# Reordered queues in a recurrent-memory, expert-attention and mixer kernel: first scores and exponents, GpSimd's tiles, and the attention's copies and outputs

**Profiler page.** One profiled execution on the slowest core, in us unless ns is written; L12 is line 12 of the kernel. 1 busy time (PEld: TensorE's weight loads), 2 busy tenths in 40 slices (PEclk: granted clock), 3 DMA queues, 4 the chain that ended last, 5 costly groups with the idle time before them and its releaser, 6 DMA issues.

```text
span 347.7 us, 7554 instructions
## 1 busy us (share of the span) xinstructions
PE 339.3 (98%) x2900; PEld 301.9 (87%) x2900; DVE 195.6 (56%) x450; ACT 167.1 (48%) x380; POOL 66.1 (19%) x93
## 2 busy tenths in 40 slices
PE   8999999999899999999999999999999999999996
PEld 3788888898789889888889998889989899998986
DVE  7799999867986877878864355311214121141213
ACT  8566778566677775765764465412111121111210
POOL 3665444140111120000024444110000000000000
PEclk9999999999999999999999999999999999999999
DMA  6788636100311510220003424000002000020002
GB/s 168 215 264 248 209 108 150 48 0 2 90 48 46 138 47 2 66 73 1 2 2 90 130 60 128 4 2 0 0 2 75 2 0 0 2 75 2 0 0 75
DMA packets 12322, 22.38 MB, mean 64 GB/s; under 512 B 1408, under 2 KB 8672, under 8 KB 12288
## 3 DMA queue, kind: packets, MB, share of 16 engines
q1 hardware_dynamic: 12288, 21.92, 22.3%
HBM read 17.59 MB, written 1.97 MB: 56 GB/s over the span
## 4 chain that ended last, share of the span: by engine, by line
PE 84%; DVE 9%; issue 3%; ACT 3%; DVEq 0%; POOL 0%; ACTq 0%; POOLq 0%
PE psS L1738 18%; PE psB L1434 18%; PE psBcell L1434 14%; PE psS L1434 8%; PE psBcell L1657 3%; PE psBcell L1640 3%; PE psS L1461 3%; PE psB L1657 2%; PE psBcell L1488 2%; PE psB L1640 2%; PE psB L1579 2%; PE psBcell L1479 1%; DVE qs L1195 1%; PE psS L1541 1%; PE psB L1510 1%
## 5 line engine op out<-in xcount | busy, mean ns | idle before, releaser
L1738 PE MATMUL psS<-w_ch_hi,rT_lo 128*128 128x320 f32 x144 | 44.5, 309 | 0.0
L1738 PE MATMUL psS<-w_ch_lo,rT_hi 128*128 128x320 f32 x144 | 44.4, 309 | 0.0
L1738 PE MATMUL psS<-w_ch_hi,rT_hi 128*128 128x320 f32 x144 | 44.3, 308 | 0.0
L1421 DVE SCALAR_TENSOR_TENSOR rT_lo<-psB,rT_hi 128x512 fp32r<-128x512 f32 x18 | 12.5, 692 | 51.3 <-ACT rT_hi L1022 51.3
L1421 DVE SCALAR_TENSOR_TENSOR rT_lo<-psBcell,rT_hi 128x512 fp32r<-128x512 f32 x18 | 12.5, 692 | 45.4 <-ACT rT_hi L1022 45.4
L1022 ACT ACTIVATE rT_hi<-psB 128x512 fp32r<-128x512 f32 x18 | 10.8, 599 | 52.1 <-PE psB L1434 52.1
L919 ACT ACTIVATE pr<-psS,negmax 128x768 f32<-128x768 f32 (+5 forms) x48 | 30.1, 639 | 11.0 <-issue 6.3
L1022 ACT ACTIVATE rT_hi<-psBcell 128x512 fp32r<-128x512 f32 x18 | 10.8, 599 | 49.7 <-PE psBcell L1434 49.7
L647 POOL TENSOR_TENSOR w_ch_lo<-raw,w_ch_hi 128x640 fp32r<-128x640 f32 (+1 forms) x10 | 16.8, 1676 | 72.6 <-ACT w_ch_hi L761 72.4
L1434 PE MATMUL psS<-ks,qs 128*128 128x512 f32 (+3 forms) x128 | 29.2, 353 | 0.4 <-DVE qs L1195 0.4
L1281 DVE TENSOR_REDUCE negmax<-psS 128x1 f32<-128x768 f32 (+5 forms) x48 | 27.6, 616 | 2.5 <-PE psS L1630 2.5
(11 more groups left out here) (325 smaller groups left out, 871.3 us busy)
## 6 DMA issues: line engine op xcount, KB each, us to landing
kq<-in_k_q SPq DMA_DIRECT2D x24, 160.0 KB
ks<-ks SPq DMA_DIRECT2D x6, 384.0 KB, 4.3
vone<-in_v SPq DMA_DIRECT2D x12, 164.0 KB, 5.0
knat<-in_kn SPq DMA_DIRECT2D x12, 160.0 KB, 3.7
sig<-in_og SPq DMA_DIRECT2D x6, 320.0 KB, 5.4
raw<-in_w_ch SPq DMA_DIRECT2D x6, 320.0 KB, 2.9
out_x<-fin SPq DMA_DIRECT2D x12, 160.0 KB, 1.9
raw<-in_w_tok SPq DMA_DIRECT2D x4, 384.0 KB, 3.2
```

What stands on the lines that cost most here:

```text
L1421: nc.vector.scalar_tensor_tensor(rT[t % RR][1][:, :], ps[:, :], 0.0, as_f32(rT[t % RR][0][:, :]), ALU.max, ALU.subtract).then_inc(free(key ...
L1738: last = nc.tensor.matmul(ps[:, 512 * (a % 2):512 * (a % 2) + D], lw, rw, start=(mm == 0 and j == 0), stop=(mm == CM - 1 and j == 2))
```

**Old kernel.**

| | us |
|---|---|
| time, median of 3 | 349.35 (349.29 to 349.44) |
| time of the profiled execution | 349.51 |
| its span in the profile | 347.7 |
| PE busy | 339.3 (98% of the span) |
| PEld busy | 301.9 (87%) |
| DVE busy | 195.6 (56%) |
| ACT busy | 167.1 (48%) |
| POOL busy | 66.1 (19%) |
| chain that ended last | PE 84%, DVE 9%, issue 3%, ACT 3% |

**Task.**

```python
for t in range(768):                                 # layer 1, state C, n, m
    m_new = maximum(f[t] + m, i[t])
    C = exp(f[t] + m - m_new) * C + exp(i[t] - m_new) * outer(v[t], k[t])
    n = exp(f[t] + m - m_new) * n + exp(i[t] - m_new) * k[t]
    y[t] = sigmoid(o[t]) * (C @ q[t]) / maximum(abs(n . q[t]), 1)
for e in range(4):                                   # layer 2, top 2 of 4
    a = softmax(causal(x @ wq[e] @ (x @ wk[e]).T / 8))
    out += gate[e] * (a @ (x @ wv[e]) @ wo[e])
h = relu(x.T @ w_tok1) @ w_tok2; u = x + h.T         # layer 3, widths 256, 1536
result = u + relu(u @ w_ch1) @ w_ch2
```

**Change tried.** PE computes the first tile's exponents before its first scores, and the products of zeros ahead of them become 18. GpSimd multiplies the queries first in its third tile (t == B), then decays the state, then takes the gate remainder; in the tiles of `SECOND_CUT` it decays the state first and multiplies the queries last; the other tiles keep their order. In the attention DVE makes its copy of `prT`, and the next maxima, before the gate norm and the probability scale; ACT copies the unit before the last before the last unit's exponents; and on PE, ACT and DVE the scale and value products of a pair stand ahead of the token rows of the pair before.

```diff
--- before.py
+++ after.py
@@ -32,7 +32,7 @@
 HD = 40
 HD1 = HD + 1
 BLK = HALF + HD
-WARM_UP = 16
+WARM_UP = 18
 NEG = -1.0e30
 AFLOOR = -104.0
 
@@ -267,7 +267,7 @@
 
         seq = [(t % B) * CHUNKS + t // B for t in range(NT)]
         NS = NT - B
-        order = [("scores", 0), ("expo", 0), ("expo", 1)]
+        order = [("expo", 0), ("scores", 0), ("expo", 1)]
         for t in range(1, NT - 1):
             order.append(("scores", t))
             if 1 <= t <= NT:
@@ -343,10 +343,10 @@
                 if u_ + 2 < NU:
                     order.append(("att", u_ + 2))
                 order += fill[u_]
+            if u_ % 2 == 0 and 2 <= u_ <= NU:
+                order += [("zb", u_ // 2 - 1), ("pv", u_ // 2 - 1)]
             if u_ % 2 == 0 and u_ >= 4:
                 order += [("x2", n) for n in x2_after(u_ // 2 - 2)]
-            if u_ % 2 == 0 and 2 <= u_ <= NU:
-                order += [("zb", u_ // 2 - 1), ("pv", u_ // 2 - 1)]
             order += mix.get(u_, [])
         X2_LAST = x2_after(NW - 1)[-1]
         order += h1_order[TM:]
@@ -705,6 +705,21 @@
                                     pattern=[[0, CHUNKS - 2], [1, P]], channel_multiplier=-1).then_inc(mask_ok, 1)
             pool.wait_ge(mask_ok, 4)
             nc.gpsimd.tensor_copy(ident_r[:, :], ident[:, :]).then_inc(consts, 1)
+            def grow_queries(t):
+
+                pool.wait_ge(kq_in[t % RA], 16 * DMAS_TILE * (t // RA + 1))
+                after_pe(pool, ("cell", t - 2))
+                nc.gpsimd.tensor_tensor(qg[t % 2][:, :, :], kq[t % RA][:, 1, :, :], eg[t % 2][:, :, :], ALU.mult)\
+                    .then_inc(qg_ok, 1)
+
+            def decay_state(t):
+
+                after_read(pool, ("state", t - B))
+                after_read(pool, ("state", t - 2))
+                nc.gpsimd.tensor_tensor(by_pair(ctmp[t % 2]), by_pair(cst[(t - B) % RC]),
+                                        eg[t % 2][:, :, P - 1:P].to_broadcast([P, PAIRS, HD1]), ALU.mult)\
+                    .then_inc(decayed, 1)
+
             for t in range(NT):
                 if t >= B:
 
@@ -714,23 +729,25 @@
                         pool.wait_ge(rows_ok, CHAIN_B[t - 1] + 1)
                     if t - 1 in LO_AT:
                         pool.wait_ge(w_in_lo_ok, LO_AT[t - 1] + 1)
-                    if t in SECOND_CUT:
+                    after_read(pool, ("egrow", t))
+                    if t == B:
+                        grow_queries(t)
+                        pool.wait_ge(vw_ok, t + 1)
+                        decay_state(t)
                         gate_left(SECOND_CUT[t])
-                    if t - 1 in SECOND_CUT:
-                        gate_parts(SECOND_CUT[t - 1])
-                    if 3 <= t < NS:
+                    elif t in SECOND_CUT:
+                        decay_state(t)
                         pool.wait_ge(xn_ok, t - 2)
-                    after_read(pool, ("egrow", t))
-                    pool.wait_ge(kq_in[t % RA], 16 * DMAS_TILE * (t // RA + 1))
-                    after_pe(pool, ("cell", t - 2))
-                    nc.gpsimd.tensor_tensor(qg[t % 2][:, :, :], kq[t % RA][:, 1, :, :], eg[t % 2][:, :, :], ALU.mult).then_inc(qg_ok, 1)
-                if B <= t < NS:
-
-                    after_read(pool, ("state", t - B))
-                    after_read(pool, ("state", t - 2))
-                    nc.gpsimd.tensor_tensor(by_pair(ctmp[t % 2]), by_pair(cst[(t - B) % RC]),
-                                            eg[t % 2][:, :, P - 1:P].to_broadcast([P, PAIRS, HD1]), ALU.mult)\
-                        .then_inc(decayed, 1)
+                        gate_left(SECOND_CUT[t])
+                        grow_queries(t)
+                    else:
+                        if t - 1 in SECOND_CUT:
+                            gate_parts(SECOND_CUT[t - 1])
+                        if t < NS:
+                            pool.wait_ge(xn_ok, t - 2)
+                        grow_queries(t)
+                        if t < NS:
+                            decay_state(t)
 
             def k_other(key, n, r):
 
@@ -955,6 +972,8 @@
             softmax_exp(0)
             v_evac(v0[5])
             for u_ in range(NU + 3):
+                if u_ == NU - 2:
+                    prT_evac(u_)
                 if u_ + 1 < NU:
                     softmax_exp(u_ + 1)
                 if u_ % 2 == 1 and 3 <= u_ < NU - 1:
@@ -964,20 +983,21 @@
                         qk_hi(key)
                     gate_exp(0)
                 if u_ < NU:
-                    prT_evac(u_)
+                    if u_ != NU - 2:
+                        prT_evac(u_)
                     for key in fill[u_]:
                         (qk_hi if key[0] == "qkproj" else v_evac)(key)
                     if u_ in GATES_AT[1:]:
                         gate_exp(GATES_AT.index(u_))
                 for j in piece_at.get(u_, []):
                     piece_hi(j)
-                if u_ % 2 == 0 and u_ >= 4:
-                    for n in x2_after(u_ // 2 - 2):
-                        x2_hi(n)
                 if u_ % 2 == 0 and 2 <= u_ <= NU:
                     zb_evac(u_ // 2 - 1)
                 if u_ in (NU - 2, NU):
                     y_hi(u_ // 2 - 1)
+                if u_ % 2 == 0 and u_ >= 4:
+                    for n in x2_after(u_ // 2 - 2):
+                        x2_hi(n)
                 for key in mix.get(u_, []):
                     if key[0] == "tok1":
                         h1_hi(key)
@@ -1350,10 +1370,6 @@
             softmax_max(1)
             gates_rank(0)
             for u_ in range(NU + 3):
-                if u_ - 1 in GATES_AT:
-                    gates_norm(GATES_AT.index(u_ - 1))
-                if u_ % 2 == 1 and u_ < NU:
-                    prob_scale(u_ // 2)
                 if u_ < NU:
                     prT_evac(u_)
                 if u_ % 2 == 1 and 3 <= u_ < NU - 1:
@@ -1363,18 +1379,22 @@
                         qk_lo(key)
                 if u_ + 2 < NU:
                     softmax_max(u_ + 2)
+                if u_ - 1 in GATES_AT:
+                    gates_norm(GATES_AT.index(u_ - 1))
+                if u_ % 2 == 1 and u_ < NU:
+                    prob_scale(u_ // 2)
                 for key in fill.get(u_, []):
                     if key[0] == "qkproj":
                         qk_lo(key)
                 if u_ in GATES_AT[1:]:
                     gates_rank(GATES_AT.index(u_))
-                if u_ % 2 == 0 and u_ >= 4:
-                    for n in x2_after(u_ // 2 - 2):
-                        x2_lo(n)
                 if u_ % 2 == 0 and 2 <= u_ <= NU:
                     y_scale(u_ // 2 - 1)
                 if u_ in (NU - 2, NU):
                     y_lo(u_ // 2 - 1)
+                if u_ % 2 == 0 and u_ >= 4:
+                    for n in x2_after(u_ // 2 - 2):
+                        x2_lo(n)
                 for key in mix.get(u_, []):
                     if key[0] == "tok1":
                         h1_lo(key)
@@ -1568,16 +1588,15 @@
                 kind = key[0]
                 if kind == "expo":
                     if key[1] == 0:
+                        pe.wait_ge(zero_ok, 1)
+                        for _ in range(WARM_UP):
+                            nc.tensor.matmul(slots["B7"][:, :], zero_b[:, :],
+                                             zero_b[:, :].unsqueeze(1).to_broadcast([P, 4, P]), start=True, stop=True)
                         pe.wait_ge(consts, NCONST - 1)
                     expo(key[1])
                 elif kind == "egrow":
                     egrow(key[1])
                 elif kind == "scores":
-                    if key[1] == 0:
-                        pe.wait_ge(zero_ok, 1)
-                        for _ in range(WARM_UP):
-                            nc.tensor.matmul(slots["B7"][:, :], zero_b[:, :],
-                                             zero_b[:, :].unsqueeze(1).to_broadcast([P, 4, P]), start=True, stop=True)
                     scores(key[1])
                 elif kind == "cell":
                     cell(key[1])
```

**Forecast.** The prediction took PE to bound the kernel over nearly all its span (98% busy), with only two early places to gain. It summed 0.4 + 0.6 + 0.1 = 1.1 us off 349.35: 348.2 us, range 347.1 to 349.8.

**Effect.** The edit cost 0.99% of the run time.

The changed kernel took 352.89 us, median of 4 runs (352.30 to 353.99), against 349.39 us for the kernel before in the same comparison: ratio 1.0099, 95% interval 1.0069 to 1.0128. It is 3.5 us slower, and the prediction had it 1.1 us faster.

A forecast was written before the change was run, and what follows sets the result against it.

The forecast's parts named there:

- the start: First tile's start: exponents ahead of scores begin 0.3 to 0.8 us sooner; DVE's lead is worth about 0.4 us.
- the first copy of prT: Attention's first gate norm: copying prT ahead of norm and scale gives back 0.6 us of PE's 1.33 us wait.
- the rest: GpSimd's sooner queries in the third tile and outputs ahead of the token rows: waits of some tenths, 0.1 us together.
- with the copy first, this wait goes: Attention's first gate norm: with prT copied at 90.65, PE's 1.33 us wait for the copy's slot disappears.
- the next slot may make PE wait: After the first prT copy: projection's remainder comes no sooner, PE may wait again, so only 0.6 of 1.33 us counted.
- the sum's price of 0.41 us a product: Start: 16 products of zeros take 6.50 us, 0.41 each; two more cost at most 0.8 us.
- GpSimd's later queries in the chain tiles: Chain tiles, in the slower case: later queries hold PE's cells, three times 0.3 us.
- The outputs ahead of the token rows: Attention: moves only waits of some tenths; 0.1 us together with GpSimd's sooner queries in the third tile.
- The way named for a slower end: Added zeros (0.8 us) stay on PE, DVE's lead is absorbed, later queries hold PE, attention returns only 0.6: 350.4 us.

**Why the prediction was wrong.**

The prediction said 348.2 us: 0.4 us from the start, 0.6 from the first copy of prT, 0.1 from the rest. The kernel took 352.89 us, 3.5 us more than before. The experiments named here were compared with a median of 349.33 us for the kernel before.

**Main cause, shown.** In the attention the change put VectorE's gate norm and probability scale behind the copy of prT and behind the next maxima. With that order alone put back, and all else left changed, the kernel took 347.62 us, so the order costs 5.3 us of 352.89 (5.0 by the changed kernel's executions at full clock, median 352.66) and the rest of the change is worth 1.7 us (349.33 to 347.62). On the kernel before, the order alone cost 2.3 us (351.64). In the changed kernel 2.9 us of the 5.3 is the place behind the maxima (352.89 to 349.98 with the scale just ahead of them) and 2.4 us the place behind the copy (349.98 to 347.62).

**Where the other 3 us come from.** The new order of outputs and token rows is good with one order of VectorE and bad with the other. With VectorE's scale early (ahead of the copy of prT, as before), the outputs ahead of the rows (with one ACT copy) save 1.2 us (348.81 to 347.62; 1.4 by the median spans, 347.0 and 345.6). With it late, they cost 0.8 us by the medians (352.13 with the rows put back, 352.89 without) and 1.3 to 1.9 us by the spans of executions at the same clock. Together that is 2.0 us by the medians and 2.7 to 3.3 us by the spans, an estimate from these figures, against the 3.0 us. So the token rows were no main cause by themselves, but they had covered part of the cost of the late scale.

**Where it was lost.** The start of zb, PE's transposes of the scale's last product (pwide), by pair of units, in the changed kernel and in the one with VectorE's order put back (both profiled at full clock):

```
pair (units)        1      2      5      7      8      9     10     11     12
                  (0,1)  (2,3)  (8,9) (12,13)(14,15)(16,17)(18,19)(20,21)(22,23)
changed           95.89 103.99 131.31 152.80 161.30 167.47 173.63 179.74 189.69
order put back    95.39 103.11 130.43 151.37 159.04 164.77 170.42 175.03 184.92
difference         0.50   0.88   0.88   1.43   2.26   2.70   3.21   4.71   4.77
```

0.9 us at the first two pairs, 0.5 around the first batch's token rows (pairs 5 to 7), 1.8 over pairs 8 to 10, 1.5 at pair 11: 4.8 us, of a difference in spans of 4.8 (350.5 and 345.7). Pairs 2 to 5, which have projections of the next phase between their units, lose nothing; the last phase has none, and there PE goes straight from its transposes and the next scores to zb. Pair by pair the lost time stands just ahead of zb, where PE waits for pwide.

**The step that failed.** The prediction took the copy's move for a gain at one place ("with the copy first, this wait goes") and priced it at one norm, 0.6 us. It left out that the next maxima (1.15 us) move ahead of the scale as well, and it did not price the same move in the eleven pairs that follow, though every odd unit runs the same code. The wait of 1.33 us did go, and with the scale behind the copy but ahead of the maxima the first zb did come 0.56 us sooner than with the scale first (94.83 against 95.39), so at that one place the 0.6 us was well sized; only 0.2 us of it was left one pair later. In place of the gain, VectorE's order as a whole cost 5.3 us. But the scale is work that is ready early (it needs only the exponents' row sums), while the copy waits for PE's transposes, the maxima for PE's scores and x_lo (what is left beside ACT's rounded x_hi) for ACT. Placed last, it no longer fills those waits, DVE idles (0.15 and 0.27 us in a pair; 0.53 with the scale between), the scale ends just when PE wants it or later, and PE's zb, its products with the values (pv) and then DVE's yf (these products times the scale) all follow. A pair of the last phase took 6.16 us where it had taken 5.65.

**The first pair.** The prediction foresaw that "the next slot may make PE wait" and still counted 0.6 us of gain. The wait that came was 1.91 us: 0.84 us that the move brings by itself, and 1.07 us because norm and scale, moved 1.8 us later, also fell beside GpSimd's subtraction for w_out_lo (92.68 to 94.24 us): pwide took 1.56 us instead of 0.49. PE led the kernel before by 0.9 us at 90 us and by nothing at 96.6. With the scale ahead of the maxima in that unit alone, pwide took 0.49 us, PE's wait was 0.84 us, the lead was kept (1.1 us at the first pv) and the kernel took 351.43 us. Set against the changed kernel's executions at full clock (median 352.66 us), that is 1.2 us for the collision.

**The start was right in kind and about right in size.** Exponents came 1.42 us sooner, where 0.3 to 0.8 was counted, since two more products of zeros cost no time that anything waited for: 18 took 6.36 us in the rows, 16 had taken 6.50. Here the sum's price of 0.41 us a product was wrong: 18 took 5.50 to 6.63 us in six profiles, and 16 took 5.86 us in another one. In part that was luck: in four of the six the exponents started at 7.16 or 7.17 us, just after VectorE had the gate parts ready (7.0), and in the slowest at 7.47. The lead shrank to 1.0 us by 20 us. With the start and GpSimd's orders alone the kernel took 348.81 us, 0.5 us faster, against 0.4 (and a share of the 0.1) in the sum. How the start and GpSimd's orders share it was not tried. GpSimd's later queries in the chain tiles did little harm if any: of the changed kernel's lead 0.1 us went between 20 and 90 us.

**The outputs ahead of the token rows depend on the scale.** The prediction gave them next to nothing. With VectorE's scale early, the rest of the attention's change (the outputs ahead of the rows, and one ACT copy ahead of the last exponents) takes the kernel from 348.81 to 347.62 us, 1.2 us faster. How the two share it was not tried, but the traces show 0.6 us of it around the first batch's token rows, before the ACT copy comes in (the zb of pair 4 starts 0.28 us sooner in the faster of the two kernels, those of pairs 8 and 10 0.84 and 0.85 us sooner). With the scale late, the rows put back ahead of the outputs made the kernel 0.8 us faster (352.89 to 352.13; more at equal clock, as said above): six matmuls a tile then cover most of PE's wait for the scale, which without them was 1.29 us at 179.74 and with them 0.22 us at 181.41.

**The way named for a slower end was another one.** It built on 0.8 us of zeros staying on PE's queue and on later queries, and reached 350.4 us. Neither is seen in the traces.

**What to carry to other kernels.**

On an in-order engine, ask of each piece what it waits for: work whose inputs are long ready belongs in the gaps before work that waits for another engine, and not behind it, even where one place in the trace shows that other engine waiting. A reorder in a loop body must be priced in every iteration, the ones without filler work above all; cure a single wait at that single place. And look at what the other engine is doing at the new time of each moved piece.

**What the runs showed of the hardware.**

VectorE was held up by GpSimd. The multiplication for pwide, with both inputs in SBUF, took 1.56 us for its two parts when it started inside GpSimd's subtraction of 1.56 us (first part 1.36 us, ending 0.15 us after GpSimd's). It was so in the three kernels with the scale behind the maxima in that unit; in the other five it took 0.49 us. At the start, VectorE's tensor_scalar for alog took 1.31 us beside GpSimd's memset (14.20 to 15.57 us), and 0.36 us in the kernel before, where it began after a like memset had ended; that is how most of VectorE's 1.7 us lead at 14 us went. The rows, changed kernel, first POOL, then DVE:

```profile
14.20 1.37 POOL L697 MEMSET gc_parts<- 128x1536 bf16 x1
...
14.34 1.31 DVE L1094 TENSOR_SCALAR alog<-fi 48x128 f32<-48x128 f32 x1
```

The Trainium skill, page SBUF — State Buffer, section Who interferes with whom, says that a VectorE instruction with two SBUF inputs contends with a GpSimd instruction that reads SBUF, that tensor_scalar can take the same pair of ports in its two-port modes, and that the later one blocks until the first is done. The trace agrees: both VectorE instructions started second and ended just after GpSimd's (0.15 and 0.08 us). Whether the tensor_scalar ran in a two-port mode no row shows. The maxima and the remainder for qs, which read PSUM, ran beside the same w_out_lo in the kernel before at their usual 1.15 and 1.12 us.

PE's clock could fall after the long wait. In the kernel with the token rows put back ahead of the outputs, all else changed, PE was nearly idle from 94 to 96 us (0.11 us busy) and was then granted about half of full speed, the lower of its two levels (1.2 and 2.4 GHz), for a while. Windows of that kernel (length, busy time of PE, PEld, DVE, ACT and POOL, granted clock, DMA share, GB/s):

```profile
94.00:96.00 2.00, 0.11 (x1) 0.14 (x2) 1.92 (x5) 1.12 (x3) 0.23 (x1) 1.00 0.22 46
96.00:98.00 2.00, 1.75 (x16) 1.48 (x17) 1.97 (x4) 0.77 (x2) 0.00 (x0) 0.53 0.52 180
98.00:100.00 2.00, 2.00 (x21) 1.77 (x18) 0.87 (x3) 0.95 (x4) 0.00 (x0) 0.62 0.00 0
```

The first pv took 3.15 us instead of 1.75, and the work after it came 1.4 us later. The same shows in the times: with VectorE's order alone on the kernel before, the one execution whose mean clock was 0.995 took 353.24 us, and the four at 1.000 took 351.53 to 351.69. In the profile of the former the granted clock was 0.50 from 98 to 100 us, after the same wait (1.92 us). A fall of this kind is seen only in the three kernels with the 1.9 us wait, and only in some of their executions: the profiled one of the changed kernel kept full clock over the same gap, another of its four had a mean clock of 0.995 and took 353.99 us, against 352.30 to 353.12 us for the three others. In the two kernels whose wait there was 0.84 or 0.85 us all 14 executions stayed at 0.999 or more. What decides between the two outcomes after the same gap these runs don't show.
